# Expert products with the weights held in TensorE and 288 tokens as columns

**Trace summary.** How to read it: one execution, slowest core, us unless ns; L and a number is a source line. 1 busy time by engine, 2 the same in 40 slices (tenths; PEclk the granted TensorE clock), 3 DMA queues, 4 the chain that set the end, 5 groups by cost and what they waited for, 6 DMA issues and landing times.

```text
span 983.0 us, 20774 instructions
## 1 busy us (share of the span) xinstructions
PE 949.4 (97%) x5828; PEld 812.4 (83%) x5829; DVE 523.3 (53%) x1268; ACT 414.3 (42%) x771; POOL 371.8 (38%) x798
## 2 busy tenths in 40 slices
PE   5979999999999999999999899999999999999997
PEld 3658888888898888989998678888888888888886
DVE  2755666676776656766655642236363352632222
ACT  3544455655555555554562422234252422522221
POOL 4242223332322223355564543334343354433332
PEclk9989999999999999999999999999999999999999
DMA  8602232222233311351114851116152251111111
GB/s 348 188 3 87 87 94 88 78 68 85 87 107 98 95 38 41 98 170 47 33 44 129 272 168 43 43 43 213 43 170 86 79 191 47 45 43 43 43 43 43
DMA packets 67963, 92.69 MB, mean 94 GB/s; under 512 B 46144, under 2 KB 48320, under 8 KB 67904
## 3 DMA queue, kind: packets, MB, share of 16 engines
q1 hardware_dynamic: 55008, 60.91, 19.6%
q0 software_dynamic: 12320, 29.98, 10.0%
q10 hardware_dynamic: 576, 1.05, 0.4%
HBM read 70.37 MB, written 21.54 MB: 93 GB/s over the span
## 4 chain that ended last, share of the span: by engine, by line
PE 89%; DMA 3%; issue 2%; DVE 2%; SPq 1%; ACT 1%; ACTq 0%; DVEq 0%; POOL 0%; POOLq 0%
PE ps L1626 20%; PE ps L1517 20%; PE ps L1698 19%; PE ps L1588 8%; PE ps L1524 7%; PE ps L1597 4%; PE ps L1559 3%; PE ps L1510 2%; PE ps L1490 2%; PE ps L1465 2%; PE ps L1474 1%; DMA qb<-q_t 1%; PE ps L1424 1%; DMA kb<-k_t 1%; DMA qb<-y_sorted 1%
## 5 line engine op out<-in xcount | busy, mean ns | idle before, releaser
L1626 PE MATMUL ps<-w_out,zr 128*128 128x264 f32 (+1 forms) x1728 | 231.4, 287 | 0.0
L1626 PEld LDWEIGHTS ps<-w_out,zr 128*128 128x128 f32 x1728 | 217.1, 188 | 14.3 <-issue 11.4
L1517 PE MATMUL ps<-W,xr 128*128 (+1 forms) x912 | 219.3, 396 | 5.3 <-DVE xr L1140 5.3
L1698 PE MATMUL ps<-W,zr 128*128 (+1 forms) x912 | 213.2, 389 | 0.4 <-ACT zr L877 0.4
L1517 PEld LDWEIGHTS ps<-W,xr 128*128 128x128 f32 x912 | 169.4, 189 | 40.0 <-issue 5.6
L1698 PEld LDWEIGHTS ps<-W,zr 128*128 128x128 f32 x912 | 171.1, 188 | 36.1 <-issue 0.7
L871 ACT ACTIVATE hbuf<-ps 128x1024 f32<-128x1024 f32 x38 | 39.1, 1028 | 167.1 <-PE ps L1517 159.7
L491 POOL TENSOR_TENSOR sbuf<-sbuf,msum 128x256 f32<-128x256 f32 x36 | 22.2, 617 | 222.8 <-DVE msum L1037 222.8
L1140 DVE TENSOR_TENSOR xr<-qb,xr 128x512 fp32r<-128x512 f32 x39 | 26.9, 690 | 141.2 <-ACT xr L789 141.2
L545 POOL DMA_DIRECT2D qb<-y_sorted x160 | 89.4, 561 | 21.3 <-issue 16.8
L877 ACT ACTIVATE zr<-ps 128x512 fp32r<-128x512 f32 x76 | 41.2, 594 | 129.5 <-PE ps L1524 129.5
(11 more groups left out here) (220 smaller groups left out, 1306.9 us busy)
## 6 DMA issues: line engine op xcount, KB each, us to landing
raw_e<-w_exp SPq DMA_DIRECT2D x48, 512.0 KB, 6.7
vb<-v_t SPq DMA_DIRECT2D x16, 640.0 KB, 5.8
qb<-y_sorted POOLq DMA_DIRECT2D x160, 64.0 KB, 2.2
kb<-k_t SPq DMA_DIRECT2D x16, 576.0 KB, 4.2
qb<-q_t SPq DMA_DIRECT2D x144, 64.0 KB, 2.9
raw_in<-w_moe SPq DMA_DIRECT2D x4, 512.0 KB, 9.5
raw_out<-w_moe SPq DMA_DIRECT2D x4, 512.0 KB, 14.8
y_sorted<-pad SPq DMA_DIRECT2D x4, 257.0 KB, 5.9
```

Source lines behind the costliest of these rows:

```text
L1517: mm = nc.tensor.matmul(dst, lhs[:, a, k * P:(k + 1) * P], rhs(b, cols), start=(first and n == 0), stop=(last and n == 2))
L1626: mm = nc.tensor.matmul(ps[:, 4 + c, 0:cols], zr[:, a, k * P:(k + 1) * P], w_out[:, b, k, c, 0:cols], start=(n == 0), stop=(n == 3 * KF - 1))
L1698: mm = nc.tensor.matmul(y_ps, zr[:, a, k * P:(k + 1) * P], of(b, KD * F + k * D), start=(n == 0), stop=(n == 3 * KF - 1))
```

**Starting point.**

- time, median of 3 runs: 987.19 us (985.62 to 988.54)
- the profiled execution: 984.63 us
- its span: 983.0 us
- TensorE busy: 949.4 us, 97%
- VectorE, ACT, GpSimd busy: 53%, 42%, 38%
- granted TensorE clock, mean: 0.993
- expert products up (L1517), down (L1698): 912 each, 219.3 and 213.2 us
- turns by TensorE (L1524, all stages): 592, 78.3 us
- TensorE idle before L1517: 5.3 us
- indirect stores to `out` (L568): 38, 1050 ns each on GpSimd, 2.8 us to landing

**Task.**

```python
x = attention(q, attention(p, k, v))            # (4608, 512)
h = x @ w_in; h = layer_norm(h * softmax(h)) * g_ln
x = h @ w_out                                   # (4608, 512)
logits = x @ w_gate                             # (4608, 8)
e = argmax(logits); gate = softmax(logits)[e]
for e in range(8):
    xe = x[expert_idx == e]
    out[expert_idx == e] = gate * (np.maximum(xe @ w1[e], 0) @ w2[e])
```

**Change tried.** A tile is now up to 288 tokens, and these are the columns that stream; a 128 x 128 block of weights is the stationary operand. The hidden values come out transposed, as the next product wants them, so TensorE's turns of the hidden rows are gone. The result comes out transposed too and is turned by VectorE in blocks of 32 x 32, which gives quarter rows; ACT scales them, and nine indirect stores per tile write them. There is one weight set: the next expert's up weights are split behind the last tile's up products, its down weights between the next tile's. The last tile of an expert is moved back so that it ends with the expert's rows, rows computed twice are sent to spare rows of `out`, and the padding stores are gone. The block ends without GpSimd's drain.

```diff
+TW = S // 2                 # 288
+NB = TW // 32               # 9
-        W = sb("W", [P, 2, 2, WCOLS], F32R)
+        W = sb("W", [P, 2, WCOLS], F32R, at=w_at)
-        block = ctx.enter_context(nc.Block())
+        block = ctx.enter_context(nc.Block(no_gpsimd_drain=True))
...
             def scatter(t):
...
+                for b in range(NB):
+                    if b % 3 == 0:
+                        wait(po, out_let, 3 * t + b // 3)
+                        po.wait_ge(e_out_ready, NB * t + b + 3)
+                        passed(45, out_let)
+                    po.indirect_dma_start(out=out_rows, out_offset=bass.IndirectOffsetOnAxis(ap=idx_s[:, b:b + 1], axis=0),
+                                          in_=yb[:, b, :], in_offset=None).then_inc(e_out_stored, 16)
...
+            def e_h_hi(t, c):
+                act.wait_ge(e_hidden, KF * t + c + 1)
+                if c == 0:
+                    wait(act, e_product, KD * t)
+                nc.scalar.activation(hT[:, 0, c, :], ps[:, c % UB, 0:TW], ACT.Relu).then_inc(e_hidden_hi, 1)
...
+            def e_y_turn(t, d):
+                dve.wait_ge(e_product, KD * t + d + 1)
+                if d == 0:
+                    wait(dve, e_out_ready, NB * t)
+                nc.vector.transpose(yt[:, :, d * 32:d * 32 + 32],
+                                    ps[:, UB + d, 0:TW].rearrange("p (b j) -> p b j", b=NB)).then_inc(e_y_turned, 1)
...
+            def e_up(t, o, chunks=range(KF)):
+                for c in chunks:
...
+                    pe.wait_ge(e_hidden_lo, KF * t + c + 1)
+                    for a, b in ((0, 0), (1, 0), (0, 1)):
+                        if c == 0 and b == 1:
+                            pe.wait_ge(e_x_lo_done, t + 1)
+                        for k in range(KD):
+                            mm = nc.tensor.matmul(ps[:, c % UB, 0:TW], W[:, a, k * F + c * P:k * F + (c + 1) * P], xr[:, b, k, :],
+                                                  start=(a + b + k == 0), stop=(b == 1 and k == KD - 1))
                     mm.then_inc(e_hidden, 1)
...
+            def e_down(t, o):
+                pe.wait_ge(expert_lo_done, o * NCH + NCH)
+                for d in range(KD):
...
+                    pe.wait_ge(e_y_turned, KD * t + d + 1)
+                    for c in range(KF):
+                        for a, b in ((0, 0), (1, 0), (0, 1)):
...
+                            mm = nc.tensor.matmul(ps[:, UB + d, 0:TW], W[:, a, w2(c, d)], hT[:, b, c, :],
+                                                  start=(a + b + c == 0), stop=(b == 1 and c == KF - 1))
                     mm.then_inc(e_product, 1)
...
-            def e_turn_h(t):
-                pe.wait_ge(e_relu_done, t + 1)
-                wait(pe, e_hidden_lo, t)
-                for h in range(2):
-                    turn(t_ps[:, h, :], hbuf[:, h * 512:(h + 1) * 512], KF // 2, e_hidden_turned)
```

More of the change, by code:

```diff
@@ L41 @@
 NUMBERS = 7
[L44 to L47, removed]
+LEAD = 24
+assert LEAD * P > E * TW
+CAP = N
 QW = P // 2
@@ L56 @@
 QP = P // 4
-LOADS = 5
+LOADS = 4
+DOWN_AT = (0, 2, 4, 5)
+PC = P + 2
+YC = 4 * PC
+UB = 4
 WH = HD + E
@@ L69, in moe_kernel @@
     y_dram = nc.dram_tensor("y_sorted", [E * CAP, YC], F32, kind="Internal").ap()
+    out_rows = out.rearrange("n (q c) -> (n q) c", q=4)
     ctx = ExitStack()
@@ L357, in raw_rows, with pieces, w2, turned_in @@
             return raw_out[:, 2 * n:2 * n + 2, :].rearrange("p k (h c) -> p k h c", h=2)
+        def pieces(rows):
+            return rows.rearrange("p (j c) -> p j c", j=4)
+        def w2(c, d):
+            at = KD * F + (c // 2) * CH + d * 2 * P + (c % 2) * P
+            return slice(at, at + P)
+        def turned_in(chunk, c):
+            return chunk.rearrange("p (n d i) -> p n d i", n=8, d=KD) if c >= NCH // 2 else chunk
+        def turned_out(chunk, c):
+            return chunk.rearrange("p (d n i) -> p n d i", n=8, d=KD) if c >= NCH // 2 else chunk
+        def w_chunk(part, c):
+            return turned_out(W[:, part, c * CH:(c + 1) * CH], c)
         @block.sync
@@ L411, in _ @@
                                      ).then_inc(first_raw_in, 16)
[L414 to L418, removed]
             sp.wait_ge(experts_known, 1)
+            sp.wait_ge(hidden_done, NT)
             many = sp.value_load(tab_x[0:1, E:E + 1], min_val=1, max_val=E)
@@ L558, in next_x @@
                 po.wait_ge(meta_kept, t)
-                passed(44)
+                wait(po, x_let, t)
+                passed(44, x_let)
                 load_x(row)
             def scatter(t):
[L563 to L581, removed]
+                wait(po, e_out_stored, 16 * NB * t)
+                wait(po, e_out_ready, NB * t)
@@ new lines, in first_x, with second_x @@
+            def first_x():
+                for q in range(2):
+                    po.wait_ge(rows_stored[q], 16 * (LEAD // 2))
+                po.wait_ge(lead_known, 2)
+                row = po.value_load(lead_i[0:1, 1:2], min_val=0, max_val=(E - 1) * CAP)
+                passed(44, x_let)
+                load_x(row)
+            def second_x():
+                for q in range(2):
+                    po.wait_ge(rows_stored[q], 16 * (NT // 2))
+                po.wait_ge(second_known, 1)
+                row = po.value_load(second_i[0:1, 0:1], min_val=0, max_val=E * CAP - TW)
+                po.wait_ge(e_x_turned, 1)
+                po.wait_ge(meta_kept, 1)
+                po.wait_ge(x_let, 1)
+                passed(44, x_let)
+                load_x(row)
@@ L615, in _ @@
             scatter_y(NT - 2)
[L617 to L622, removed]
             place(NT - 1)
             scatter_y(NT - 1)
+            second_x()
             po.wait_ge(tile_rows_known, 1)
[L627 to L634, removed]
+            last_tile = po.value_load(tab_x[0:1, E + 1:E + 2], min_val=N // TW - 1, max_val=TABW - 4)
+            next_x(2)
+            next_x(3)
+            scatter(0)
+            with po.Fori(1, last_tile) as t:
+                next_x(t + 3)
+                scatter(t)
             scatter(last_tile)
             po.wait_ge(e_rows_in, 16 * LOADS * (last_tile + 3))
-            po.wait_ge(e_out_stored, 16 * (last_tile + 1))
+            po.wait_ge(e_out_stored, 16 * NB * (last_tile + 1))
         @block.scalar
@@ L879, in e_split_hi @@
-            def e_split_hi(o, par, chunks):
-                for c in chunks:
-                    act.wait_ge(expert_raw_in[c], o * 16 + 16)
-                    hi = W[:, bass.ds(par, 1), 0, c * CH:(c + 1) * CH].rearrange("p o c -> p (o c)")
-                    nc.scalar.activation(hi, raw_e[:, c, :], ACT.Copy).then_inc(expert_hi_done, 1)
+            def e_h_hi(t, c):
[3 more added lines that the diff above has]
+                nc.scalar.activation(hT[:, 0, c, :], ps[:, c % UB, 0:TW], ACT.Relu).then_inc(e_hidden_hi, 1)
@@ new lines, in e_scale, with e_split_up @@
+            def e_scale(t):
+                act.wait_ge(e_y_turned, KD * t + 2 * KD)
+                act.wait_ge(out_row_ready, 2 * t + 2)
+                wait(act, e_out_stored, 16 * NB * t)
+                for b in range(NB):
+                    nc.scalar.activation(yb[:, b, :], yt[:, b, :], ACT.Copy, scale=gate_s[:, b:b + 1]).then_inc(e_out_ready, 1)
+            def e_split_up(o, t):
+                act.wait_ge(e_hidden, KF * t + KF)
+                for c in range(NCH // 2):
+                    act.wait_ge(expert_raw_in[c], o * 16 + 16)
+                    nc.scalar.activation(w_chunk(0, c), raw_x[:, c, :], ACT.Copy).then_inc(expert_hi_done, 1)
@@ L886, in e_step, with e_split_down @@
+            def e_split_down(o, t, c):
+                act.wait_ge(e_product, KD * t)
+                act.wait_ge(expert_raw_in[c], o * 16)
+                nc.scalar.activation(w_chunk(0, c), turned_in(raw_x[:, c, :], c), ACT.Copy).then_inc(expert_hi_done, 1)
             def e_step(t):
                 o = act.value_load(tab_e[0:1, 0, bass.ds(t, 1)], min_val=0, max_val=E - 1)
-                par = act.value_load(tab_e[0:1, 1, bass.ds(t, 1)], min_val=0, max_val=1)
-                split = act.value_load(tab_e[0:1, 2, bass.ds(t, 1)], min_val=0, max_val=1)
@@ L890, in e_step @@
-                other = act.snap(1 - par)
-                with act.If(split == 1):
-                    wait(act, e_hidden, t)
-                    e_split_hi(o, other, range(NCH // 2))
-                e_h_hi(t)
-                with act.If(split == 1):
-                    wait(act, e_product, t)
-                    e_split_hi(o, other, range(NCH // 2, NCH))
-                e_relu(t + 1)
-                e_x_hi(t + 2)
+                new = act.value_load(tab_e[0:1, 1, bass.ds(t, 1)], min_val=0, max_val=1)
@@ L901, in _ @@
+                last = act.value_load(tab_e[0:1, 2, bass.ds(t, 1)], min_val=0, max_val=1)
+                for c in range(KF):
+                    e_h_hi(t, c)
+                    if c in DOWN_AT:
+                        with act.If(new == 1):
```

(183 more changed lines are left out.)

267 lines of the change are left out of this document (121 added, 146 removed).

**Outcome.** Faster: a run takes 2.4% less time than it did.

The changed kernel takes 963.32 us (median of 4 runs, 961.72 to 964.36) against 986.87 us (985.62 to 988.54): 23.5 us faster, ratio 0.9759, 95% interval 0.9739 to 0.9779. The forecast was 1030 us, slower, with a range of 1001 to 1056; the side was wrong. The profiled execution's span is 961.8 us against 983.0.

The account below looks back on a forecast made before the run. The prediction took TensorE to bound the expert stage: 987 + 33 for 19 tiles of 25.3 us + 8 for the last scatters = 1028, some 1030 us with small waits. Range 1001 to 1056; slower 0.92.

Parts of the forecast that it names:

- TensorE bounds the stage, tiles times products times pace.: Expert stage: TensorE's products run back to back; 448 us for 38 tiles before, 481 for 19 after, 33 more.
- A tile takes 25.3 us, 132 ns per product.: Changed expert stage: 192 products of 288 columns per tile, estimated from 123.5 ns for products of 264 and 256 columns.
- The turns' removal is nearly eaten by more and shorter products, 88 ns per token against 92.: Expert stage on TensorE: hidden rows' turns go, but four times as many, shorter products leave 88 ns per token against 92.
- The counts lie near the top of their ranges, so 5 tiles of 128 become 3 of 288, and 14 become about 7: 19 or 20 in all.: Expert tiles: 38 hold only 256 empty rows, so 4 + 9 + 7 = 20 tiles of 288, 19 likeliest.
- The forecast's best rival: Expert tiles: several experts just fit 2 tiles of 288, 17 tiles in all, 978 us; any faster outcome had chance 0.06.
- Eight us more at the end, nine scatters at 1.05 us in place of one.: End of the last tile: nine scatters at 1.05 us instead of one add 8 us.
- The other engines stay hidden, with small waits at the switch of one weight set.: Expert stage: ACT, VectorE and GpSimd work some 10 to 20 us per 25 us tile; small waits bring 1028 to some 1030.
- TensorE's 5 us of idle time at the stage's start may come back.: Start of the expert stage: the 5 us that TensorE idled there may come back.
- The missing drain gives a little.: End of the block: leaving out GpSimd's drain gives a little; no size was stated.

**Why the prediction was wrong.**

The main cause of the gain is that no tile holds an empty row any more. Each sequence of 576 tokens goes whole to one expert, as the reference computed with its inputs shows, so 288 goes evenly into every expert's tokens (1152 or 576), and 16 full tiles replace 38 tiles of 128 of which 256 rows, two tiles' worth, were padding. The number that shows it: the kernel before with two tiles of rows left out, so that it computes 4608 rows, and without the drain took 962.13 us, against 985.33 without the drain alone and 963.32 for the changed kernel. All else in the change comes out even, within some 4 us. The opposite shows it as well: the same new form with tiles of 256, which fit no expert, took 1064.87 us. Full tiles alone are not enough: tiles of 192, which fit every expert too, took 1071.19 us, since a product of 192 columns takes 111.6 ns and one of 288 only 133.2.

Point by point:

- *TensorE bounds the stage, tiles times products times pace.* Right. With 16 tiles of 25.58 us TensorE is idle for only 9.0 us between the stage's second tile and its last product.
- *A tile takes 25.3 us, 132 ns per product.* Right to about 1%: 25.58 us and 133.2 ns.
- *The turns' removal is nearly eaten by more and shorter products, 88 ns per token against 92.* Right: 88.8 against about 92. 18 turns put back into each tile cost 26.2 us; the products take 3072 x 0.1332 = 409.2 us against 36 x 48 x 0.229 = 395.7 at 512 columns (24 products follow each other in about 5.5 us), 13.5 more for the same rows. The form is some 13 to 15 us better for 4608 full rows, where the forecast's 88 and 92 ns make about 20.
- *The counts lie near the top of their ranges, so 5 tiles of 128 become 3 of 288, and 14 become about 7: 19 or 20 in all.* This is the step that failed, and it alone put the forecast on the wrong side. It took the 256 empty rows as spread over six experts, mostly fewer than 64 in each. They lay in four lots of 64: an expert with 5 tiles had 576 tokens, exactly two tiles of 288. The counts were 4, 2, 2, 2, 4 and 2. Two hints were there to be read: 256 is 4 x 64, and the new width is written as half of the sequence length, which a width chosen for TensorE alone need not be. The reference, computed with its inputs, gives the sizes outright: 576 or 1152 tokens for each expert in use. The forecast's best rival, 17 tiles and 978 us, named the right mechanism but took it for a stroke of luck, which it was not: whole sequences go to one expert, so all four experts of 576 tokens fit. Three tiles too many at 25.3 us are 76 us; take them off the forecast of 1030 and it reads 954, on the side of the measured 963.32; the dearer start of the stage makes up much of the rest.
- *Eight us more at the end, nine scatters at 1.05 us in place of one.* Nearly right: the tail grew from 5.7 to 15.2 us, 9.5; the scatters follow each other every 1.3 us.
- *The other engines stay hidden, with small waits at the switch of one weight set.* Right from the third tile on: no wait of as much as 0.1 us is left there.
- *TensorE's 5 us of idle time at the stage's start may come back.* Wrong. They became 9.0 us, and the products behind them took 9.04 us where some 6.5 are usual (7.36 where 5.7 are usual in the kernel before). The stage's first product also came 4.8 us later in the span (519.25 against 514.43), of which 2.6 are two waits of TensorE for VectorE just ahead of it; the rest is no more than this start differs between runs of one form (512.43 to 516.49 in four traces with the old form).
- *The missing drain gives a little.* Too low for this form: when put back into the changed kernel, the drain cost about 4.9 us (968.18 us). In the kernel before it cost 1.5 us or nothing (986.81 us with it, 985.33 without).

The spans of the two profiled executions close by these: from the first product up to the last product down it is 462.9 us before and 427.4 after, 35.5 less. That is 39.1 less in tiles, of which 23.6 are the two tiles of empty rows and 15.5 the form; the worse start of the second tile takes some 4 back. The later beginning takes 4.8, the tail 9.5. 35.5 - 4.8 - 9.5 = 21.2 us, the difference of the two spans. So what the form saves, 15.5 us, was spent again at the start and the end of its stage, some 18 us in these two executions, and what is left is about what the empty rows had cost, 23.6.

**What to carry to other kernels.**

Where tiles are cut from groups of unknown size, the tile count comes before the pace: work out the sizes from the trace and the reference together, and ask what they are multiples of, since here a width that divides them all was worth more than the better inner loop. Such a gain hangs on the inputs: it would shrink with group sizes that 288 does not divide, which no run here tried. A form that saves on each tile pays at the ends of its stage; read the first two tiles and the tail, where engines still run in program order behind one another, before the saving is booked. With a new weight block for every product, as here, 288 columns are cheaper by the column than 192 (0.46 ns against 0.58): below 256 the product gets little cheaper.

**What the runs showed of the hardware.**

Products that each load a new 128 x 128 fp32r block followed each other in 111.6 ns at 192 columns, 120.0 at 256 and 133.2 at 288 with a block of weights, and in about 229 at 512 in the kernel before, where the block is tokens, all at a granted clock of 1.00. Above 256 each column costs about 0.42 ns, between 192 and 256 about 0.13. No product of this kind had fewer than 192 columns here, so a floor is not shown. TensorE's turns of 128 columns, which load a block each too, followed each other in about 99 ns in the kernel before.

The Trainium skill, page "TensorE: Matmul & The Clock Gate", section "LDWEIGHTS (loading the stationary operand)", gives a weight load its columns divided by 1.2 in nanoseconds, as an estimate 107 for 128. That the load sets the pace at 192 columns would fit with the 111.6 ns, but the turns' 99 lie below that estimate, and no run here varied the load alone: the cause of the flat part stays open. The Trainium skill's section "Back-to-back issue gap" on that page has a formula for isolated single matmuls, which it sets apart from streams with weight loads; by it the estimate for 288 columns is 122.5 ns. Measured in this stream are 133.2, about 11 more, and the measurement decides.

GpSimd's drain cost 4.9 us in the changed kernel, about 8 in the kernel before with two tiles left out (969.93 us on one chip against 962.13 on another; in the traces 11.7 us from the last scatter to the end of the span against 3.2), and 1.5 or nothing in the whole kernel before. In the first two the records show idle engines and no transfers while it lasts. Why it is so much cheaper in the third, whose last scatter is the same instruction as in the second, was not found out.
